# Waiting for an expert's split weights piece by piece

**Trace summary.** How to read it: one execution, slowest core, us unless ns; L and a number is a source line. 1 busy time by engine, 2 the same in 40 slices (tenths; PEclk the granted TensorE clock), 3 DMA queues, 4 the chain that set the end, 5 groups by cost and what they waited for, 6 DMA issues and landing times. The chain is left out here.

```text
span 1448.6 us, 24529 instructions
## 1 busy us (share of the span) xinstructions
PE 1361.4 (94%) x7653; PEld 1200.4 (83%) x7653; DVE 850.3 (59%) x1622; ACT 620.5 (43%) x1523; POOL 383.8 (26%) x307
## 2 busy tenths in 40 slices
PE   3999999999999999749978999998999999999998
PEld 2788888888888888638867888878999999999997
DVE  2889999999999998554434444436532323332232
ACT  2878888888888887311243011005411111111111
POOL 2222222222222225566789013023101010200000
PEclk9999999999999999759989999999999999999999
DMA  7665555555656564257567222015300000000000
GB/s 167 144 155 126 126 126 126 126 126 127 133 130 133 132 133 128 82 162 226 182 205 236 68 66 73 22 44 174 117 30 15 30 15 31 15 22 1 0 23 22
DMA packets 125023, 144.91 MB, mean 100 GB/s; under 512 B 48352, under 2 KB 90848, under 8 KB 122912
## 3 DMA queue, kind: packets, MB, share of 16 engines
q1 hardware_dynamic: 109872, 103.37, 29.1%
q10 hardware_dynamic: 11648, 29.36, 6.4%
q0 software_dynamic: 3440, 11.27, 2.7%
HBM read 84.48 MB, written 19.66 MB: 72 GB/s over the span
## 5 line engine op out<-in xcount | busy, mean ns | idle before, releaser
L609 ACT ACTIVATE p_hl<-ps_t 128x512 fp32r<-128x512 f32 (+1 forms) x336 | 195.8, 585 | 80.3 <-PE ps_t L783 78.0
L733 DVE TENSOR_TENSOR p_hl<-ps_t,p_hl 128x512 fp32r<-128x512 f32 (+1 forms) x336 | 217.5, 667 | 14.8 <-ACT p_hl L609 9.2
L861 PE MATMUL ps_o<-p_hl,v_hl 128*128 128x512 f32 x576 | 204.8, 436 | 1.2 <-DVE kept_rows L683 1.2
L783 PE MATMUL ps_t<-ident,probs 128*128 128x128 f32 x1296 | 196.3, 273 | 0.7 <-DVE p_hl L733 0.4
L783 PEld LDWEIGHTS ps_t<-ident,probs 128*128 128x128 f32 x1296 | 159.9, 140 | 27.1 <-DVE kept_rows L653 2.8
L625 ACT ACTIVATE probs<-ps_s_late,neg_max 128x384 f32<-128x384 f32 x288 | 164.9, 577 | 30.7 <-DVE neg_max L676 29.2
L1670 ACT ACTIVATE silu<-ps_g 128x384 f32<-128x384 f32 x72 | 35.4, 492 | 315.4 <-PE ps_g L1776 315.4
L895 PE MATMUL ps_s_late<-kq_t 128*128 128x384 f32 x640 | 158.9, 359 | 8.3 <-ACT probs L625 6.6
L1723 DVE TENSOR_TENSOR silu<-ps_g,silu 128x384 f32<-128x384 f32 x72 | 40.1, 558 | 210.8 <-ACT silu L1670 210.8
L1103 POOL TENSOR_TENSOR w_parts<-raw_w,w_parts 128x1024 fp32r<-128x1024 f32 x56 | 132.1, 2402 | 91.3 <-ACT w_parts L1169 91.3
L1169 ACT ACTIVATE w_parts<-raw_w 128x1024 fp32r<-128x1024 f32 x56 | 58.5, 1058 | 212.5 <-POOL w_parts L1103 97.9
(11 more groups left out here) (196 smaller groups left out, 2847.6 us busy)
## 6 DMA issues: line engine op xcount, KB each, us to landing
raw_w<-in_moe_w ACTq DMA_DIRECT2D x56, 512.0 KB, 4.2
kq_t<-kept_rows SPq DMA_DIRECT2D x32, 608.0 KB, 6.3
kq_t<-kept_rows SPq DMA_DIRECT2D x32, 320.0 KB, 7.1
raw_k<-in_k SPq DMA_DIRECT2D x32, 288.0 KB, 5.6
raw_v<-in_v SPq DMA_DIRECT2D x16, 576.0 KB, 4.9
kq_t<-kept_rows SPq DMA_DIRECT2D x32, 288.0 KB, 7.1
raw_q<-in_q SPq DMA_DIRECT2D x32, 256.0 KB, 4.0
y_by_slot<-x_out SPq DMA_DIRECT2D x25, 256.0 KB
```

The costliest lines, as they stand in the source:

```text
L609: nc.scalar.activation(p_hi[prob_ring(kind, m)][:, 0:w], T[ring(kind, j)][:, 0:w], ACT.Copy).then_inc(hi_ready, 1)
L733: nc.vector.tensor_tensor(p_lo[n][:, 0:w], t[:, 0:w], p_hi[n][:, 0:w].bitcast(F32), ALU.subtract).then_inc(t_free, 1)
L783: last = nc.tensor.transpose(dst[:, n * P:(n + 1) * P], src, ident[:, :])
L861: last = nc.tensor.matmul(O[:, :], v_hl[v_par][:, c * P:(c + 1) * P], part[:, :], start=(i == 0 and n == 0), stop=(i == CH - 1 and n == 1))
```

**Starting point.**

| | before |
|---|---|
| median of 3 runs (range) | 1451.9 us (1449.99 to 1455.48) |
| profiled execution, its own time | 1450.36 us |
| its span | 1448.6 us |
| granted TensorE clock, mean of the span | 0.975 of full |
| TensorE matmul busy | 1361.4 us, 94% |
| VectorE busy | 850.3 us, 59% |
| ScalarE busy | 620.5 us, 43% |
| GpSimd busy | 383.8 us, 26% |

**Reference program.**

```python
for e in range(E):                      # E = 8, N = 2304 tokens, D = 512, F = 1024
    mask = e_idx == e
    h = np.maximum(x[mask] @ w1[e], 0.0)
    ye = h @ w2[e]
    out[mask] = gate_w[mask, None] * eom[mask, e, None] * ye
```

**Modification.** The up product loops over the four input chunks outside and over the two 512 column halves inside, and waits for one w1 piece ahead of each chunk, where it waited for all four ahead of the first matmul. The down product waits for a w2 piece ahead of every second chunk, where it waited for all four. The matmuls are the same in number and shape; both halves of the up product now finish within its last six matmuls.

```diff
                     e = expert(i)
 
-                    pe.wait_ge(w_ready[0], W1P * e + W1P)
                     pe.wait_ge(xst_ready, i + 1)
                     base = pe.snap((e % 2) * (2 * WCOLS))
-                    for h in range(FH):
-                        for c in range(DC):
+                    for c in range(DC):
+
+                        pe.wait_ge(w_ready[0], W1P * e + c + 1)
+                        for h in range(FH):
                             at = c * F + h * 512
                             xh, xl = (t[:, c * P:(c + 1) * P] for t in (xst_hi, xst_lo))
                             nc.tensor.matmul(HB[h][:, :], xh, dyn(0, base, 0, at), start=(c == 0), stop=False)
                             nc.tensor.matmul(HB[h][:, :], xh, dyn(0, base, 1, at), start=False, stop=False)
                             last = nc.tensor.matmul(HB[h][:, :], xl, dyn(0, base, 0, at), start=False,
-                                                                    stop=(c == DC - 1))
-                        last.then_inc(up_half, 1)
+                                                    stop=(c == DC - 1))
+                            if c == DC - 1:
+                                last.then_inc(up_half, 1)
...
                     e = expert(i)
-                    pe.wait_ge(w_ready[1], W2P * e + W2P)
                     pe.wait_ge(ht_ready, FH * (i + 1))
...
                     for c in range(FC):
+                        if c % (FC // W2P) == 0:
+
+                            pe.wait_ge(w_ready[1], W2P * e + c // (FC // W2P) + 1)
                         at = c * D
```

**Estimate beforehand.** TensorE was taken to set the expert stage's pace except in three waits for split w1 (18.3 us). Gains of 4 to 6.5 and 5 to 6, summed as 9 to 12, less 1 us, gave 1441.5 us, range 1437.5 to 1448.

**Outcome.** About level: a run takes 0.42% less time than it did.

| | before | after |
|---|---|---|
| median, 7 runs each (range) | 1452.62 us (1449.42 to 1455.48) | 1446.25 us (1444.35 to 1447.42) |
| ratio after / before, 95% interval | | 0.9958 [0.9945, 0.997] |
| profiled execution, its span | 1448.6 us | 1442.7 us |
| TensorE matmul busy | 1361.4 us | 1360.2 us |

The kernel is 6.4 us faster. The prediction had 10.4 us (1451.9 to 1441.5); the time lies inside its range of 1437.5 to 1448, in the upper part. The gain of 0.42% is short of the 0.5% that it held likeliest to be passed (73%), and falls to the outcome it gave 23%.

What follows compares the result with a forecast made beforehand.

Steps and rivals of the forecast that it cites:

- The first wait: Expert stage, TensorE's first wait for split w1: product ends near 650.2 instead of 656.7 us, 4 to 6.5 us gained.
- The lower bound: First wait at the low clock: the product ends near 652.7 us, the 4 us end of the gain.
- What follows moves with it: After the first wait, later work shifts earlier too: a down product releases expert 3's w2 split, GpSimd then runs without break.
- the ways to a slower kernel: Strongest: each added wait with a register value opens a 0.1 us matmul bubble, 15 us lost against 10, 1457 us; slower 4%.
- The second wait: TensorE's second wait for split w1: its gain is swallowed, because the next tile waits for GpSimd again.
- The third wait: TensorE's third wait for split w1: product ends near 767.5 instead of 773.2 us, another 5 to 6 us gained.
- The added waits: Six more semaphore waits per tile, 150 in all, mostly hidden: 1 us taken off the gain.
- The relu's lost overlap: First half's ReLU loses its overlap; tile 0's relu and transposes come about 1 us later, hidden behind piece two.
- The sum: Expert stage, gains of the waits together: 9 to 12 us, with 1 us taken off for added waits.

**Why the prediction was right about the waits and too large in its sum.**

**The main cause.** The change speeds up two of three waits for a new expert's weights by about 6 us each, and a gap that it opens between them takes the first gain back and 1.8 us more. Waiting piece by piece let tile 1's up product end 6.1 us sooner and the product after the third wait 5.8 us sooner, both counted from the start of GpSimd's first piece. But TensorE then reached tile 2's down product ahead of a chain that does not depend on the weights: tile 0's result, ready at 655.6 us, was stored only at 669.6, behind a 1792 KB save in the same queue; tile 1's result, in the same single buffer, could be copied only at 675.9; tile 2's hidden rows were ready at 679.2. TensorE stood idle for 5.3 us, and its next matmuls ran at a granted clock of 0.50 (1.2 GHz) for 4.8 us: that down product took 8.0 us (679.50 to 687.53) instead of 5.7 (682.01 to 687.68). From the transposes ahead of it to those behind it 13.9 us passed, against 6.0 with the gap gone. So 6.1 - 7.9 + 5.8 = 4.0 us of gain were left. With the store issued ahead of the save the changed kernel took 1440.5 us. It took 1447.6 us in the same session with the store behind the save and the down product's single wait put back, and 1446.3 us in another session as it is, while the same move on the kernel before changed nothing (ratio 1.0006, 95% interval 0.9991 to 1.002). Counted from the first up product, the expert stage then lasted 335.3 us against 347.0 before: 11.7 us, the gains of both waits. The change by itself has 343.2 us, 3.8 less than before.

**The first wait** was forecast at 4 to 6.5 us, because only six of 24 matmuls are left behind the fourth piece. Measured 6.1. Right. The lower bound was not worked out from rows: at the low clock matmuls start 0.43 us apart, so six take 2.6 us and the product would have ended near 651.4, not 652.7.

**"What follows moves with it"** was the step that failed. The prediction followed the weights downstream (GpSimd's split, released by a down product) and took the rest of tile 1 to 7 as bound by TensorE alone, because TensorE showed no other wait there before. It did not ask what else the tiles were about to wait for. In the trace before, VectorE already waited 6.0 us for tile 0's store, and 1.3 us were left between tile 2's hidden rows (680.7) and its down product (682.0). The chain does not move with TensorE, so a move of more than 1.3 us ran into it. Neither the sum nor the ways to a slower kernel had a term for this; that the time still fell inside the range is due to the range's width, not to foresight.

**The second wait** was to be swallowed by the third, which waits for GpSimd again: so it was. The product at the second wait ended at 748.0 instead of 754.9 us, and the third product still waited 3.9 us for its first piece.

**The third wait** was forecast at 5 to 6 us, its product ending near 767.5. From the first piece it ended 5.8 us sooner: right in size. But the forecast had those pieces come 4 to 6 us earlier as well, by the failed step, and counted from the first up product they came 2.0 us later. That the product ended at 767.4 is luck: the attention stage of that trace had ended 1.9 us earlier, which hid the delay.

**The added waits** were priced at 1 us, with 15 us (0.1 us for each of 150) as the way to a slower kernel; no row stood behind either figure. With six more waits a tile the matmuls still start 0.23 us apart, a tile behind the third wait takes 12.5 us in both traces, and with the three more waits of each down product taken away the kernel was no faster (1447.6 us). They are free as far as it shows.

**The relu's lost overlap** was forecast to be hidden behind the weight pieces. The first tile's transposes start together behind both halves, after 2.5 us of idle time where there were 1.3, and the first awaited product still came 6.1 us sooner, so it was indeed hidden.

**The sum**, 9 to 12 us less 1, had the right two gains in it. With tile 0's store ahead of the save the changed kernel was 10.0 us faster than the kernel before in the same session, against the 10.4 forecast; as it is, the gap took 7.9 us.

**What remains.** The medians differ by 6.4 us (95% interval 4.4 to 8.0), the two traces' expert stages by 3.8 us. The size of the gain is less certain than the 6.4 suggest: the kernel before had 1452.6 us in the 7 runs beside it and 1450.5 in 25 later runs, and against the latter the changed kernel's 1446.3 us are 4.2 less. Also, where the attention stage ends moves over 4.5 us in the six traces, though it is the same in all. The part of 6.4 us beyond the expert stage is put down to this spread, which is argued and was not tested.

**What to carry to other kernels.**

When a wait on the pacing engine gets shorter, look at that engine's next inputs in the trace before and measure how long before their use each one was ready: the smallest slack, here 1.3 us, is how far the work can move before another chain holds it. A single buffer whose release goes through a DMA queue is such a chain, above all where a larger transfer with a wait of its own stands ahead in the program of the queue.

Where work is to run while its data arrive in pieces, put the piece in the outer loop, so that only one piece's work is left behind the last piece: waiting piece by piece in the old loop order kept 15 of 24 matmuls behind it and cost 6 to 7 us (1447.9 against 1440.5 us, both with tile 0's store ahead of the save), about a third of it by the lower clock that three matmuls a piece led to.

**What the runs showed of the hardware that was not expected.**

Feeding TensorE in short portions can lower its clock though no idle time is long. This showed in a kernel that waited piece by piece but did one column half after the other, so that three matmuls followed each of the first weight pieces, 2.3 us apart. At the second wait it was busy for 1.9 of 4.6 us, idle for 1.4 us at most at a time, and then the granted clock was 0.50 (1.2 GHz) for 5.9 us. At the third it was busy for 2.2 of 4.9 us, again idle for 1.4 us at most, and the clock was 0.50 for 6.3 us. In the changed kernel six matmuls follow each piece: at the second wait it was busy for 6.5 of 8.5 us, idle for 0.9 us at most, and the clock stayed at 1.00. At its third wait, behind 3.9 us of idle time, the clock was 0.50 for 3.4 us with six matmuls a piece as well.

The Trainium skill says in "TensorE: Matmul & The Clock Gate", section "What's actually happening", that a gate passes part of the clock pulses depending on how busy TensorE has been lately, and that a throttled clock is the default. These figures agree with the first; no run here was made to show the second.
